# Splitting the second layer's weights and inputs on VectorE, and rounding its g on ScalarE, in an attention and two-MLP kernel

**Trace summary.** One profiled execution on the slowest core, in us unless ns is written; L12 is line 12 of the kernel. 1 busy time (PEld: TensorE's weight loads), 2 busy tenths in 40 slices (PEclk: granted clock), 3 DMA queues, 4 the chain that ended last, 5 costly groups with the idle time before them and its releaser, 6 DMA issues.

```text
span 858.6 us, 15686 instructions
## 1 busy us (share of the span) xinstructions
PE 848.8 (99%) x6681; PEld 718.7 (84%) x6681; DVE 565.1 (66%) x661; ACT 456.8 (53%) x627; POOL 258.0 (30%) x192
## 2 busy tenths in 40 slices
PE   9999999999999999999999999999999999999998
PEld 7888888888888888888877878888888888888887
DVE  8888766556666655653436677667667667667665
ACT  6787675576656557657787453343343343343332
POOL 3753344333334422202384783012022022020000
PEclk9999999999999999999999999999999999999999
DMA  9533421222232122202221411001101101100101
GB/s 323 193 120 113 164 99 56 63 90 63 72 98 97 55 63 90 65 1 46 93 62 50 147 37 38 37 1 37 37 1 38 37 1 37 37 1 1 37 1 37
DMA packets 23095, 56.70 MB, mean 66 GB/s; under 512 B 6128, under 2 KB 8432, under 8 KB 23024
## 3 DMA queue, kind: packets, MB, share of 16 engines
q1 hardware_dynamic: 17856, 44.87, 16.0%
q10 hardware_dynamic: 5168, 10.82, 3.6%
HBM read 44.28 MB, written 9.44 MB: 63 GB/s over the span
## 4 chain that ended last, share of the span: by engine, by line
PE 89%; POOL 4%; DVE 3%; ACT 3%; issue 1%; ACTq 0%; POOLq 0%; DVEq 0%
PE y_ps L961 41%; PE h_ps L907 21%; PE a_ps L990 10%; PE h_ps L990 9%; PE a_ps L764 2%; PE a_ps L741 1%; PE a_ps L754 1%; POOL win_lo L686 1%; DVE g_lo L1446 1%; POOL more_early L689 1%; ACT win_hi L1118 1%; PE y_ps L771 1%; PE h_ps L729 1%; POOL w_raw L677 1%; PE y_ps L907 1%
## 5 line engine op out<-in xcount | busy, mean ns | idle before, releaser
L961 PE MATMUL y_ps<-g_hi,wout_hi 128*128 128x512 f32 x576 | 226.1, 393 | 3.7 <-DVE g_lo L1446 3.6
L961 PE MATMUL y_ps<-g_lo,wout_hi 128*128 128x512 f32 x576 | 225.4, 391 | 0.0
L961 PE MATMUL y_ps<-g_hi,wout_lo 128*128 128x512 f32 x576 | 224.0, 389 | 0.0
L907 PE MATMUL h_ps<-x_split,win_hi 128*128 128x512 f32 (+1 forms) x576 | 177.0, 389 | 0.1
L1453 DVE TENSOR_TENSOR mid<-mid 128x1024 f32<-128x1024 f32 x48 | 60.9, 1269 | 149.5 <-ACT mid L1187 149.5
L1446 DVE TENSOR_TENSOR g_lo<-mid,g_hi 128x1024 fp32r<-128x1024 f32 x95 | 147.6, 1554 | 3.2
L961 PEld LDWEIGHTS y_ps<-g_hi,wout_hi 128*128 128x128 f32 x576 | 108.3, 188 | 25.5 <-DVE g_lo L1446 6.0
L961 PEld LDWEIGHTS y_ps<-g_hi,wout_lo 128*128 128x128 f32 x576 | 108.2, 188 | 23.5
L961 PEld LDWEIGHTS y_ps<-g_lo,wout_hi 128*128 128x128 f32 x576 | 108.5, 188 | 18.9
L907 PEld LDWEIGHTS h_ps<-x_split,win_hi 128*128 128x128 f32 x576 | 105.7, 188 | 22.0 <-DVE x_split L1389 0.2
L1245 ACT ACTIVATE mid<-h_ps,neg_ln 128x1024 f32<-128x1024 f32 x47 | 52.5, 1118 | 123.3 <-PE h_ps L907 122.9
(11 more groups left out here) (188 smaller groups left out, 1362.2 us busy)
## 6 DMA issues: line engine op xcount, KB each, us to landing
att<-in_att SPq DMA_DIRECT2D x20, 584.0 KB, 5.4
att<-in_att SPq DMA_DIRECT2D x20, 512.0 KB, 3.6
w_raw<-in_w_in SPq DMA_DIRECT2D x16, 384.0 KB, 3.8
w_raw<-in_w_out SPq DMA_DIRECT2D x16, 384.0 KB, 4.0
x_dram<-mid ACTq DMA_DIRECT2D x6, 768.0 KB, 3.6
x_raw<-x_dram SPq DMA_DIRECT2D x5, 768.0 KB, 4.4
out<-mid ACTq DMA_DIRECT2D x5, 768.0 KB, 3.8
mid<-in_first_T SPq DMA_DIRECT2D x2, 512.0 KB, 5.6
```

The source lines that it names most:

```text
L907: m = nc.tensor.matmul(ps, a, b_, start=n == 0, stop=n == len(terms) - 1)
L961: m = nc.tensor.matmul(y_ps[:, o, :], a, b_, start=unit == 0 and t == 0 and j == 0, stop=unit == UNITS - 1 and t == 1 and j == 2, skip_gro ...
```

**Timings so far.**

| | us |
|---|---|
| median of 3 runs | 863.72 (863.52 to 863.77) |
| profiled execution, time | 860.09 |
| profiled execution, span | 858.6 |

**Reference program.**

```python
for t in range(S):
    cur = np.einsum('bhd,bhe->bhde', u[None] * kt, vt)
    y[:, :, t] = np.einsum('bhd,bhde->bhe', rt, state + cur)
    state = w[None, :, :, None] * state + np.einsum('bhd,bhe->bhde', kt, vt)
...
h = x @ w_in                                   # first MLP
sp = np.where(h > 20.0, h, np.log1p(np.exp(np.minimum(h, 20.0))))
x = (h * np.tanh(sp)) @ w_out
...
h = x @ w_in                                   # second MLP
g = np.where(h > 0.0, h, np.exp(np.minimum(h, 0.0)) - 1.0)
return g @ w_out
```

**Modification.** The remainders of the second layer's weight blocks and of its x (groups 1 to 5) move from GpSimd to VectorE, where they stand after the late prefix add and ahead of ELU; the x remainder is divided over two steps. GpSimd is left with the forms; those of units 1, 2, 4 and 5 go to two spare places in `x2_raw`, so a form waits only for the remainder that last used its place. The weight blocks get another order of steps. ScalarE rounds g (`round_g`) after the third prefix copy of the next step, and VectorE computes g_lo only after the early add of the next step. The load of x group 1 waits for the weights whose forms lie in `x2_raw`.

```diff
@@ -50,11 +50,10 @@
             7: [(OUT, 6), (OUT, 7)]}
 W1_ORDER = W1_FIRST + [x for _v in sorted(W1_STEPS) for x in W1_STEPS[_v]]
 
-W2_STEPS = {}
-for _j, _v in enumerate((2, 3, 4, 5, 7, 9, 10, 11)):
-    W2_STEPS.setdefault(ALL - UNITS + _v, []).append((IN, _j))
-for _j, _v in enumerate((3, 5, 8, 10, 11, 12, 13, 14)):
-    W2_STEPS.setdefault(ALL - UNITS + _v, []).append((OUT, _j))
+W2_STEPS = {ALL - UNITS + _v: _blocks for _v, _blocks in (
+    (1, [(IN, 0)]), (3, [(IN, 1), (IN, 2), (OUT, 0)]), (5, [(IN, 3), (IN, 4), (OUT, 1), (OUT, 2)]),
+    (8, [(IN, 5), (OUT, 3)]), (9, [(OUT, 4)]), (10, [(IN, 6)]), (11, [(IN, 7)]), (12, [(OUT, 5), (OUT, 6)]),
+    (14, [(OUT, 7)]))}
 W2_ORDER = [x for _v in sorted(W2_STEPS) for x in W2_STEPS[_v]]
 W_BUFS = 3
 FAST = GROUP // 2
@@ -147,6 +146,8 @@
         k_powT, r_powT = pow_kr[:, 0], pow_kr[:, 1]
         pow_chunk = pow_kr[:, :, :, HALF:HALF + C]
         x_sums = w_raw[W_BUFS - 1][:, :]
+        spare_sums = x2_raw[:, :, :].rearrange("p t n -> p (t n)")
+        spare_sums = [spare_sums[:, i * EXTRA * 128:(i + 1) * EXTRA * 128].rearrange("p (s n) -> p s n", n=128) for i in range(2)]
 
         h_ps = ctx.enter_context(nc.psum_tensor("h_ps", [128, 2, 512], f32))
         y_ps = ctx.enter_context(nc.psum_tensor("y_ps", [128, KT + 1, 512], f32))
@@ -300,6 +301,13 @@
                 return [t[:, n, :, :] for t in more_early]
             return [t[:, n - EARLY_UNITS, :, :] for t in more_late]
 
+        def sums_of(n):
+
+            return spare_sums[n % 3 - 1] if n < EARLY_UNITS and n % 3 else w_sums
+
+        def sums_before(n):
+            return n - 1 if n == UNITS - 1 else n - 3
+
         def fast(V):
             return V - ALL
 
@@ -323,14 +331,6 @@
                 return 0
             g, rest = divmod(V - (ALL - UNITS + 5), UNITS)
             return g if rest == 0 and 0 < g < GROUPS else None
-
-        def rest_of_x(engine, g):
-            rest = x_more[g % 2][:, 1, :]
-            engine.wait_ge(x2_hi_done, g + 1)
-            engine.tensor_tensor(x_lo[g % 2][:, 0:KT, :], x2_raw[:, :, :], x_hi[g % 2][:, 0:KT, :].bitcast(f32), ALU.subtract)
-            engine.tensor_tensor(x_lo[g % 2][:, KT, :], x_sums[:, 0:GROUP], x_hi[g % 2][:, KT, :].bitcast(f32), ALU.subtract)
-            engine.tensor_tensor(rest, x_sums[:, GROUP:], x_more[g % 2][:, 0, :].bitcast(f32), ALU.subtract)\
-                  .then_inc(x2_done, 1)
 
         def decayed_T(engine, n):
             t = kr_T(n).rearrange("p i a (b t) -> p (i a) b t", t=C)
@@ -397,6 +397,7 @@
                             sp.dma_start(half, stored[:, t, :, b_, :]).then_inc(x2_loaded, 16)
                 else:
                     sp.wait_ge(x2_done, g)
+                    w_ready(sp, 1, IN, EARLY_UNITS - 1)
                     sp.dma_start(x2_raw[:, :, :], x2_dram[g].rearrange("p (t n) -> p t n", t=KT)).then_inc(x2_loaded, 16)
 
             sp.dma_start(w_col[:, :], w).then_inc(pow_in, 16)
@@ -670,24 +671,17 @@
                 raw, _, _ = w_views(j)
                 a11, a12, a21, a22 = raw[:, 0, 128:], raw[:, 1, 128:], raw[:, 0, 0:128], raw[:, 1, 0:128]
                 pool.wait_ge(w_in_sem[j % W_BUFS], 16 * (j // W_BUFS + 1))
-                if j > N_W1:
-                    pool.wait_ge(w2_done, j - N_W1)
-                pool.tensor_tensor(w_sums[:, 0, :], a21, a22, ALU.add).then_inc(w_form, 1)
+                kept = sums_of(n)
+                if sums_before(n) >= 0:
+                    w_ready(pool, 1, IN, sums_before(n))
+                elif n > 0:
+                    pool.wait_ge(x2_done, 1)
+                pool.tensor_tensor(kept[:, 0, :], a21, a22, ALU.add).then_inc(w_form, 1)
                 pool.wait_ge(w_form, 3 * n + 1)
                 pool.tensor_tensor(a21, a11, a21, ALU.subtract).then_inc(w_form, 1)
-                pool.tensor_tensor(w_sums[:, 1, :], w_sums[:, 0, :], a11, ALU.subtract).then_inc(w_form, 1)
+                pool.tensor_tensor(kept[:, 1, :], kept[:, 0, :], a11, ALU.subtract).then_inc(w_form, 1)
                 pool.wait_ge(w_form, 3 * n + 3)
-                pool.tensor_tensor(w_sums[:, 2, :], a12, w_sums[:, 1, :], ALU.subtract).then_inc(w_forms, 1)
-
-            def weight_lo(j):
-                raw, hi, lo = w_views(j)
-                kind, n = w_block(j)
-                pool.wait_ge(w_hi_done, j + 1)
-                m = pool.tensor_tensor(lo, raw, hi.bitcast(f32), ALU.subtract)
-                if kind == IN:
-                    more_hi, more_lo = w_more(n)
-                    m = pool.tensor_tensor(more_lo, w_sums, more_hi.bitcast(f32), ALU.subtract)
-                m.then_inc(w2_done, 1)
+                pool.tensor_tensor(kept[:, 2, :], a12, kept[:, 1, :], ALU.subtract).then_inc(w_forms, 1)
 
             def x_forms_of(g):
                 b11, b12, b21, b22 = [x2_raw[:, t, half * FAST:(half + 1) * FAST] for t in range(2) for half in range(2)]
@@ -707,20 +701,10 @@
 
             pool.wait_ge(attn_ps, N_ITEMS)
             x_forms_of(0)
-            next_w = N_W1
-            weight_forms(next_w, 0)
-            for V in range(ALL - UNITS + 2, 2 * ALL):
-                for _ in W2_STEPS.get(V, []):
-                    weight_lo(next_w)
-                    next_w += 1
-                for i, (kind, n) in enumerate(W2_STEPS.get(V + 1, [])):
-                    if kind == IN:
-                        weight_forms(next_w + i, n)
-                if x2_group_at(V) is not None:
-                    rest_of_x(pool, x2_group_at(V))
-                g = x2_group_at(V + 1)
-                if g is not None:
-                    x_forms_of(g)
+            for n in range(UNITS):
+                weight_forms(N_W1 + W2_ORDER.index((IN, n)), n)
+            for g in range(1, GROUPS):
+                x_forms_of(g)
 
         @block.tensor
         def _(pe):
@@ -1112,7 +1096,7 @@
                     act.wait_ge(w_forms, n + 1)
                     if n >= EARLY_UNITS:
                         act.wait_ge(g_done, ALL)
-                    act.activation(w_more(n)[0], w_sums, ACT.Copy)
+                    act.activation(w_more(n)[0], sums_of(n), ACT.Copy)
                 elif j >= N_W1:
                     act.wait_ge(y_unit, ALL - UNITS + n + 1)
                 act.activation(hi, raw, ACT.Copy).then_inc(w_hi_done, 1)
@@ -1132,6 +1116,12 @@
                 act.wait_ge(h_sum, fast(V) + 1)
                 act.wait_ge(g_split, V - 1)
                 act.activation(T[V % 2], h_bank(V)[:, 0:2, :], ACT.Exp).then_inc(e_done, 1)
+
+            def round_g(V):
+
+                act.wait_ge(g_done, V + 1)
+                act.wait_ge(y_unit, V - 1)
+                act.activation(g_hi[V % 2][:, :, :], T[V % 2], ACT.Copy).then_inc(g_hi_done, 1)
 
             def last_exponential(t):
 
@@ -1275,6 +1265,7 @@
                     exponential(V - 1)
                     keep_prefix(V, 1)
                     keep_prefix(V, 2)
+                    round_g(V - 1)
                     if group_ends:
                         drain_tile((V - LAG) // UNITS, 0)
                     keep_prefix(V, 3)
@@ -1433,15 +1424,29 @@
 
             def weight_lo(j):
                 raw, hi, lo = w_views(j)
+                kind, n = w_block(j)
                 dve.wait_ge(w_hi_done, j + 1)
-                dve.tensor_tensor(lo, raw, hi.bitcast(f32), ALU.subtract).then_inc(w1_done, 1)
+                m = dve.tensor_tensor(lo, raw, hi.bitcast(f32), ALU.subtract)
+                if j < N_W1:
+                    m.then_inc(w1_done, 1)
+                    return
+                if kind == IN:
+                    more_hi, more_lo = w_more(n)
+                    m = dve.tensor_tensor(more_lo, sums_of(n), more_hi.bitcast(f32), ALU.subtract)
+                m.then_inc(w2_done, 1)
+
+            def second_weights(V):
+                for j, at in enumerate(HI_STEP):
+                    if j >= N_W1 and at == V:
+                        weight_lo(j)
 
             def split_g(V):
                 i = V % 2
                 dve.wait_ge(g_done, V + 1)
                 if V >= 2:
                     dve.wait_ge(y_unit, V - 1)
-                dve.tensor_copy(g_hi[i][:, :, :], T[i]).then_inc(g_hi_done, 1)
+                if V < ALL or V == 2 * ALL - 1:
+                    dve.tensor_copy(g_hi[i][:, :, :], T[i]).then_inc(g_hi_done, 1)
                 dve.wait_ge(g_hi_done, V + 1)
                 dve.tensor_tensor(g_lo[i][:, :, :], T[i], g_hi[i][:, :, :].bitcast(f32), ALU.subtract)\
                    .then_inc(g_split, 1)
@@ -1473,7 +1478,6 @@
                 dve.tensor_scalar(T[i], T[i], 1.0, -1.0, ALU.min, ALU.add).then_inc(elu_step, 1)
                 dve.wait_ge(elu_step, V - ALL + 1)
                 dve.tensor_tensor(T[i], h_bank(V)[:, 0:2, :], T[i], ALU.max).then_inc(g_done, 1)
-                split_g(V)
 
             def last_add(t):
 
@@ -1502,6 +1506,20 @@
                 dve.tensor_copy(g_hi[i][:, t, :], part).then_inc(g_hi_done, 1)
```

(22 more changed lines are left out.)

**Effect.** New time over old: 0.9932, so faster.

The changed kernel takes 856.11 us (median of 5, 854.92 to 858.07) against 863.52 us (860.61 to 863.77) for the kernel before; the ratio on record is 0.9932 (that of the two medians would be 0.9914), interval [0.9912, 0.9952], so 4.1 to 7.6 us less. The page of the profile after: its span, the busy shares, and the shares of the chain that ended last.

What follows compares the result with a forecast made beforehand. The prediction took TensorE to bound the second layer, at 8.007 us per step. Gains of 3.1 and 0.9 us, plus about 0.3 for slow matmuls, led to a forecast of 859.4 us, range 857.8 to 862.2; faster 0.80.

Steps and rivals of the forecast that it cites:

- eight steps of the second layer: The steps while second-layer weights are still being split: 67.89 us, 3.84 us over eight usual steps, expected to shrink to about 0.7.
- about 0.7: Loss expected to stay in those early steps, from one or two remainders ahead of ELU on VectorE in five steps.
- the one of 0.91 us: TensorE's first wait for g_lo at the end of the first layer, expected to go, counted as 0.9 us.
- the one of 1.32: TensorE's second wait for g_lo at the end of the first layer, left unchanged: a last load waits for its first remainder.
- 0.3 for slow matmuls after a wait: Extra gain on TensorE of about 0.3 us, for the slow first matmuls after a wait.
- 40 later steps unchanged: Second-layer steps after the early eight: nothing should change, since the fourth prefix copy still comes in time.
- 0.65 us of room: Slack for ScalarE's fourth prefix copy, estimated to end at 533.47 us, before TensorE needs it; about 0.65 us.
- the feared way to slower: Room too small: late prefix copy costs 0.15 us in each of 40 later steps, 6 us, giving 865.4 us; slower 0.07.
- The terms of the sum: 3.1 us from the early second-layer steps, 0.9 from the first-layer wait, about 0.3 from slow matmuls after a wait.

**Why the direction was right and the size was not.**

**The main cause of the gain is that GpSimd's forms of a weight block no longer wait for GpSimd's remainder of the block before it.** In the kernel before, both shared one place and one queue, and the chain went round: remainder on GpSimd (1.85 us and about 1 us or more for the sums), four forms, rounding on ScalarE, remainder. ScalarE stood in that circle and started its sigmoid or exponential late. The kernel before with three places for the forms, and the forms ahead of the remainders in GpSimd's queue, gained 4.70 us of the 5.26 that the traces show for the whole change, with every remainder still on GpSimd. Moving the remainders to VectorE (0.96 and 0.55 us) is a second remedy: with them and the rest of the change, but one place for the forms, 3.06 us were gained. One place is then enough in the second layer's early steps (64.08 us), but not at the end of the first layer (52.36 us against 50.10). The whole change holds both remedies.

Point by point:

- Forecast: eight steps of the second layer lose 3.84 us to that circle, and about 0.7 would stay because remainders stand ahead of ELU on VectorE in five of them. Right in mechanism, wrong in size: 64.10 us were left for eight steps of 8.007, so 0.04 us of loss, although seven of the eight steps hold remainders. They fill the time in which VectorE waits for ScalarE's exponential anyway (1.09 us in a step without them), and what they delay the later work still absorbs: ELU's maximum ended up to 1.0 us later than the usual 3.95 us after the step's first product, and TensorE waited for none of it.
- Forecast: of two waits of TensorE at the end of the first layer the one of 0.91 us goes, and the one of 1.32 stays since one step splits four blocks in three buffers. The first went; the second fell to 0.44 us. The mechanism is there (ScalarE waited 2.58 us for the last block's load), but it was priced at what another cause had cost before. That stage gained 1.71 us; I had 0.9, and 0.3 for slow matmuls after a wait.
- Forecast: 40 later steps unchanged, since 0.65 us of room are left for the fourth prefix copy, which ScalarE makes behind the rounding. Right in the number, 320.26 us before and after and about 1 us of room, but in part by luck. The room was read from the first of these steps alone. There the maximum ended 4.88 us after the step's first product; in most later steps of the kernel before it ended after 3.95 us, but in steps 62, 70, 78 and 86, in which GpSimd computes an x remainder, after 5.77. There the rounding has no room: in the two kernels that had it beside GpSimd's x remainders each of these four steps took 8.34 to 8.36 us instead of 8.01, and the 40 steps 1.40 to 1.46 us more. So the feared way to slower is real. The change avoids it because it moves the x remainders too (the maximum then ends after 4.42 us in these steps), and the forecast didn't count on that.
- The rounding on ScalarE brought nothing. Without it the kernel took 855.26 us (ratio 0.9934) and the last two steps 8.19 us; in all four kernels with it they took 8.38 to 8.43. Their traces show where: VectorE's last g_lo ended just ahead of a matmul of TensorE that took 0.50 us instead of 0.39 (849.75 and 849.80 us in the changed kernel), and the kernels without the rounding have no such matmul there.
- The first step that failed for the number is the size of the gain. The terms of the sum came to 4.3 us and the stages gained 5.26: the 0.7 us left over in the eight steps and the 1.32 us wait left as it is were too cautious.
- The second, and the larger, is the base. The 4.3 us were taken from a median of 863.72 us, of three executions (863.52 to 863.77), while the profiled execution of that kernel had taken 860.09. Of 28 executions in later rounds the 21 with a mean granted clock of 0.999 or 1.000 took 859.98 to 862.03 us, and the seven with 0.997 or 0.998 took 862.05 to 863.87. The base lies among the latter, though the clock of its three executions is not on record. After the change four of five executions had 1.000, with a median of 856.06 us, 5.4 below the 861.45 of those 21, which is near the 5.26 of the stages. Taken from 861.45 us the 4.3 us would have given 857.2. So of the 3.3 us between the forecast of 859.4 and the measured 856.11 us about 1.0 come from the sizes and 2.3 from the base.

Not tried: the new order of the weight blocks by itself. It isn't needed for most of the gain, since the kernel with the forms ahead kept the old order and had 50.06 us for the first layer's last steps.

**What to carry to other kernels.**

When a chain goes through a slow engine, look first at what makes its next piece wait: two more places, and a queue with the next piece ahead, gave here 4.70 of the 5.26 us that the whole change gave, without moving the work to a faster engine. Work put on another engine lands in a queue and delays what stands behind it: price it against the first wait that follows, as the prefix copy behind the rounding here, and in every kind of step, not in one. And take the base of a forecast from the executions whose stages you read: a median 3.6 us above the profiled execution holds something that the profile doesn't show.

**What the runs showed of the hardware.**

VectorE's first step of ELU (128x1024, in place in SBUF) takes 0.69 us alone and up to 2.97 us when GpSimd has started the long operation of an x remainder (3.54 us) ahead of it; g_lo takes 1.23 us and up to 2.81. The Trainium skill, page "SBUF — State Buffer", section "Who interferes with whom", says that the two engines share a pair of SBUF ports, and that where both need it, whichever issues first holds it for its whole instruction. The traces agree where they overlap: in the changed kernel with the x remainders on GpSimd, the operation that began at 574.07 us ended at 576.61, 0.56 us after GpSimd's, which ran from 572.49 to 576.05.

```profile
572.49 3.56 POOL L338 TENSOR_TENSOR x_split<-x_raw,x_split 128x1536 fp32r<-128x1536 f32 x1 [50.85 <-ACT x_more L1299]
...
574.07 2.54 DVE L1487 TENSOR_SCALAR mid<-mid 128x1024 f32<-128x1024 f32 x1 [1.10 <-ACT mid L1127]
```

In five of the eight traces TensorE stops for 0.8 to 0.9 us near 67 us with nothing that the profile shows to wait for, and in four the granted clock of the first 25 us is 0.93. In the changed kernel it was 0.50, the lower of the two levels, from 12 to 14 us, after TensorE had been busy for all of the 5 us from 5 to 10; in the kernel before TensorE was as busy there, and the clock stayed at 1.00. The starts of step 42 go with the two: 407.43 and 407.91 us with neither, 408.62 and 409.52 with the stop alone, 409.56 with the lower clock alone, 410.64 to 410.78 with both. The code up to there is the same in all eight kernels, and executions of one kernel show a mean clock of 1.000 as well as 0.998; what brings the two on stays open.
